# First tiles of an attention recurrence loaded turned, their bonus sums taken on TensorE, and TensorE's loop over token blocks written out

## The diff under test

- All four first tiles are loaded as r and k already turned, and as rows only k and v (two of three parts). early_turn, the copies from its banks and the separate loads of v are gone. DVE scales all four tiles in SBUF.
- The bonus sums are made from the scaled r and k: their product (POOL for tiles 0 to 2, DVE for tile 3) goes through four matmuls against a block matrix of u times w (`u_blk`), and ACT copies the eight sums per token. u comes as four rows, is placed by two matmuls, and is scaled by DVE. POOL makes the lower half of every diagonal, ACT the upper.
- All early state updates move to after the second hidden(); with them their DVE halves. The order of the weight chunks changes, and chunk 2 is loaded only after the early outputs.
- TensorE's loop over blocks 1 to 3 is a Python loop (written out); its `slot_begun` increments between waits are gone. The other engines keep their loops.
- The counts of warming matmuls change: 14 instead of 4 at the start, then 1, 1, 1, 2 instead of 2, 0, 3, 2, 3, 4.

```diff
 W1C = 2 * DM
-W1_ORDER = [(0, 0), (0, 1), (1, 0), (1, 1)] + [(m, c) for c in range(2, FT1 // 2) for m in range(2)]
+W1_ORDER = [(0, 0), (1, 0), (0, 1), (1, 1)] + [(m, c) for c in range(2, FT1 // 2) for m in range(2)]
 NW1 = len(W1_ORDER)
 W1_EARLY = 3
 RAW_SLOTS = 4
...
+WARM_FIRST, WARM_WAITS = 14, (1, 1, 1, 2)
+POOL_SETUP = 7
+POWERS_DONE, SETUP = 11, 13
...
@@ -215,7 +225,11 @@
         def added_of(i, j):
-            return ps[:, (6, 3, 7, 6)[j], 0:PAIRS * D]
+            return ps[:, 6 + j % 2, j // 2 * 256:j // 2 * 256 + PAIRS * D]
+
+        def ruk_bank(j):
+
+            return ps[:, 2 + j % 2, 0:H]
...
             def load_rk(i, j):
-                for half in range(2):
+                for half in (1, 0):
+                    if early(i) and half == 0:
+                        sp.wait_ge(gaps_zeroed[j], (2, 2, 1, 1)[j])
                     sp.dma_start(rk_of(i, j)[half * HB:half * HB + D].rearrange("p a n -> p (a n)"),
                                  rk[bass.ds(i, 1), half].rearrange("a d n -> (a d) n")).then_inc(
                                      ld_early_rk[j] if early(i) else ld_rk[j % 2], 16)
...
-                    sp.dma_start(mine[:, 0:2], rows[:, 0:2]).then_inc(ld_rkv[j], 16)
+                    sp.dma_start(mine[:, 1:3], rows[:, 1:3]).then_inc(ld_rkv[j], 16)
                     return
                 sp.dma_start(mine, rows).then_inc(ld_rkv[j % 2], 16)
...
             sp.wait_ge(init_dve, 1)
             sp.dma_start(w_col[HB:HB + D, 0, :], w_cols[1]).then_inc(ld_w, 16)
+            for j in range(J):
+                load_rk(j, j)
             load_rows(0, 0)
             load_rows(1, 1)
-            sp.wait_ge(gaps_zeroed[2], 1)
-            load_rk(2, 2)
+            load_w1(sp, 0)
             load_rows(2, 2)
             load_rows(3, 3)
-            load_v(0)
-            sp.wait_ge(gaps_zeroed[3], 1)
-            load_rk(3, 3)
-            for j in range(1, J):
-                load_v(j)
-            for n in range(RAW_SLOTS - 1):
-                load_w1(sp, n)
+            load_w1(sp, 1)
             for j in range(2):
                 sp.wait_ge(scores_done, j + 1)
+                sp.wait_ge(ruk_summed, j + 1)
                 load_rk(J + j, j)
-            sp.wait_ge(ruk_summed, J)
-            load_w1(sp, RAW_SLOTS - 1)
+            sp.wait_ge(early_y_done, J)
+            for n in range(2, RAW_SLOTS):
+                load_w1(sp, n)
+            sp.dma_start(u_all[:], u_row.partition_broadcast(P)).then_inc(u_laid, 16)
             sp.dma_start(gcol[:], g_ln).then_inc(ld_g, 16)
...
+            for j in range(2):
+                nc.gpsimd.memset(rkT[32:HB, j, 1], 0.0).then_inc(gaps_zeroed[j], 1)
...
-            pool.wait_ge(pool_ready, 2)
+            nc.gpsimd.memset(u_places[0:PAIRS], 0.0).then_inc(pool_ready, 1)
+            pool.wait_ge(pool_ready, 3)
+            nc.gpsimd.affine_select(out=u_places[0:PAIRS], in_=u_places[0:PAIRS], compare_op=ALU.not_equal, fill=1.0, base=-1,
+                                    pattern=[[1, PAIRS * H + 1]], channel_multiplier=-2 - H).then_inc(pool_ready, 1)
             nc.gpsimd.affine_select(out=ident[:], in_=ident[:], compare_op=ALU.not_equal, fill=1.0, base=0,
                                     pattern=[[1, P]], channel_multiplier=-1).then_inc(pool_ready, 1)
             nc.gpsimd.affine_select(out=causal[:], in_=causal[:], compare_op=ALU.is_gt, fill=0.0, base=0,
                                     pattern=[[1, C]], channel_multiplier=-1).then_inc(pool_ready, 1)
             nc.gpsimd.memset(minus_half[:], -0.5).then_inc(pool_ready, 1)
+            nc.gpsimd.memset(xT_flat[:, 640:640 + J * PAIRS * BLOCK], 0.0).then_inc(mixed_zeroed, 1)
+
+            def product_early(j):
+                pool.wait_ge(rkT_scaled, j + 1)
+                both = rk_of(j, j)[0:KR]
+                nc.gpsimd.tensor_tensor(product_of(j, j)[0:KR], both[:, 0], both[:, 1], ALU.mult).then_inc(product_done, 1)
...
+                if early(i):
+                    loaded(pool, 1, i, j)
...
-            for j in range(J):
-                products(j, j)
-            decayed(0, 0)
+            product_early(0)
+            product_early(1)
+            diagonal(0)
+            product_early(2)
+            diagonal(1)
             diagonal(2)
             diagonal(3)
-            decayed(1, 1)
             pool.wait_ge(w1_hi_done, 1)
             nc.gpsimd.tensor_tensor(win_lo[:, 0:W1C], raw(0), f32(win_hi[:, 0:W1C]), ALU.subtract).then_inc(w1_lo_done, 1)
-            for j in range(2, J):
+            for j in range(J):
                 decayed(j, j)
             pool.wait_ge(scores_done, J)
...
             act.wait_ge(warm_ready, 1)
             nc.scalar.activation(x2T_flat[32:HB, 1024:2048].rearrange("p (a n) -> p a n", n=P),
...
@@ -603,17 +615,17 @@
                 act.wait_ge(ruk_summed, j + 1)
                 if j == 0:
                     act.wait_ge(pool_ready, POOL_SETUP)
-                if j == 3:
-                    act.wait_ge(early_y_done, 1)
-                for half in range(j // 2, 2):
-                    for q in range(PAIRS):
-                        h = 2 * q + half
-                        last = nc.scalar.activation(attn_of(j, j)[half][:, q], ident[:], ACT.Identity,
-                                                    scale=ruk[:, j, h:h + 1])
-                    last.then_inc(diag_ready, 1)
+                for q in range(PAIRS):
+                    h = 2 * q + 1
+                    last = nc.scalar.activation(attn_of(j, j)[1][:, q], ident[:], ACT.Identity, scale=ruk[:, j, h:h + 1])
+                last.then_inc(diag_ready, 1)
+
+            def copy_ruk(j):
+                act.wait_ge(ruk_turned, j + 1)
+                nc.scalar.activation(ruk[:, j], ruk_bank(j), ACT.Copy).then_inc(ruk_summed, 1)
             def mixed(j):
-                act.wait_ge(ld_v[j], 16)
+                act.wait_ge(ld_rkv[j], 16)
...
+            k_decays()
+            copy_ruk(0)
             diagonal(0)
-            k_decays()
+            copy_ruk(1)
             diagonal(1)
             mixed(0)
+            copy_ruk(2)
+            copy_ruk(3)
             mixed(1)
             diagonal(2)
+            w1_hi(0)
+            mixed(2)
+            diagonal(3)
             early_hi(0)
-            mixed(2)
-            w1_hi(0)
-            diagonal(3)
             mixed(3)
             early_hi(1)
             early_hi(2)
@@ -778,10 +794,9 @@
                 dve.wait_ge(init_dve, count[0])
             link(nc.vector.memset(w_col[:], 1.0))
-            link(nc.vector.memset(u_all[:], 0.0))
-            nc.vector.memset(relu[:, 0:P], 0.0).then_inc(rows_zeroed, 1)
-            dve.wait_ge(rows_zeroed, 1)
-            link(nc.vector.memset(relu[0:1, 0:P], 1.0))
+            link(nc.vector.memset(u_blk[:], 0.0))
+            nc.vector.memset(rkT[32:HB, 0, 0], 0.0).then_inc(gaps_zeroed[0], 1)
+            nc.vector.memset(rkT[32:HB, 1, 0], 0.0).then_inc(gaps_zeroed[1], 1)
             link(nc.vector.memset(powers[:, :, 0:1], 1.0))
             dve.wait_ge(ld_w, 32)
...
-                if a == 0:
-                    dve.wait_ge(k_decayT_ready, 2)
-                dve.wait_ge(early_turned, a + 1)
-                last = nc.vector.tensor_tensor(rk_of(0, 0)[0:KR, a], ps[0:KR, a], flat_decay[:, a], ALU.mult)
-                if a:
-                    last.then_inc(rkT_scaled, 1)
+            dve.wait_ge(k_decayT_ready, 2)
             def scale(j):
-                if j < 2:
-                    dve.wait_ge(early_turned, 2 * j + 2)
-                    source = ps[0:KR, 2 * j:2 * j + 2]
-                else:
-                    loaded(dve, 0, j, j)
-                    source = rk_of(j, j)[0:KR]
-                nc.vector.tensor_tensor(rk_of(j, j)[0:KR], source, flat_decay, ALU.mult).then_inc(rkT_scaled, 1)
+                loaded(dve, 0, j, j)
+                mine = rk_of(j, j)[0:KR]
+                nc.vector.tensor_tensor(mine, mine, flat_decay, ALU.mult).then_inc(rkT_scaled, 1)
             def sum_ruk(i, j):
-                dve.wait_ge(ruk_done, i + 1)
+                dve.wait_ge(ruk_done, i - J + 1)
                 nc.vector.reduce_sum(ruk[:, j], product_of(i, j).rearrange("p (h d) -> p h d", d=D), AX_X).then_inc(
                     ruk_summed, 1)
-
-            scale_first(0)
             def w1_lo(n):
                 m, c = W1_ORDER[n]
@@ -836,13 +838,8 @@
                 dve.wait_ge(scores_done, i + 1)
                 dve.sem_inc(mask_begun, 1)
-                for half in range(2):
-                    if j < 2:
-                        dve.wait_ge(diag_ready, 2 * j + 1 + half)
-                    elif half:
-                        dve.wait_ge(diag_ready, j + 3)
-                    else:
-                        dve.wait_ge(diag_low_ready, j - 1)
+                for half in (0, 1) if j == 3 else (1, 0):
+                    dve.wait_ge((diag_low_ready, diag_ready)[half], j + 1)
```

(160 more changed lines are left out.)

18 lines of the change are left out of this document (4 added, 14 removed).

## The program it belongs to

```python
def _attn_ref(r, k, v, w, u):                      # 4 batches, 8 heads, 768 tokens, 48 wide
    state = zeros((B, H, D, D))
    for t in range(S):
        kt, vt, rt = k[:, :, t], v[:, :, t], r[:, :, t]
        cur = einsum('bhd,bhe->bhde', u[None] * kt, vt)
        y[:, :, t] = einsum('bhd,bhde->bhe', rt, state + cur)
        state = w[None, :, :, None] * state + einsum('bhd,bhe->bhde', kt, vt)
    return y
x = y as 3072 tokens x 384
h = maximum(x @ w_in, 0); x = (h * h) @ w_out      # 384 -> 2048 -> 384
h = x @ w_in2                                      # 384 -> 1024
solu = h * softmax(h); ln = (solu - mean) / sqrt(var + 1e-6) * g_ln
out = ln @ w_out2                                  # 1024 -> 384
```

## The kernel as it stood

| what | value |
|---|---|
| time, median of 3 (lowest to highest) | 668.15 us (667.0 to 668.38) |
| the profiled execution | 666.52 us, its span 664.7 us |
| PE busy | 660.0 us, 99% of the span |
| DVE, ACT, POOL busy | 429.6, 279.5, 191.1 us |
| granted TensorE clock | 1.0 |
| chain that ended last | PE 97%, ACT 1%, DVE 1% |
| DMA | 68.48 MB, 273 GB/s in the first fortieth of the span |

### Its profile

How to read it: one execution, slowest core, us unless ns; L and a number is a source line. 1 busy time by engine, 2 the same in 40 slices (tenths; PEclk the granted TensorE clock), 3 DMA queues, 4 the chain that set the end, 5 groups by cost and what they waited for, 6 DMA issues and landing times.

```text
span 664.7 us, 15061 instructions
## 1 busy us (share of the span) xinstructions
PE 660.0 (99%) x5692; PEld 562.4 (85%) x5692; DVE 429.6 (65%) x767; ACT 279.5 (42%) x450; POOL 191.1 (29%) x175
## 2 busy tenths in 40 slices
PE   8999999999999999999999999999999999999998
PEld 7888888888888888888888888888899999999998
DVE  7897864455454553554545443567798888888872
ACT  6645343332432333323423243444455555555552
POOL 7834450333314430334224000001122333232310
PEclk9999999999999999999999999999999999999999
DMA  8546630334123320343022020120244444444431
GB/s 273 158 125 200 179 96 1 85 89 113 50 71 93 85 83 0 86 111 119 16 82 87 25 88 1 56 72 33 95 151 151 160 162 159 150 150 150 150 119 48
DMA packets 46090, 68.48 MB, mean 103 GB/s; under 512 B 4897, under 2 KB 35106, under 8 KB 46050
## 3 DMA queue, kind: packets, MB, share of 16 engines
q1 hardware_dynamic: 44256, 63.20, 30.4%
q10 hardware_dynamic: 1794, 4.72, 2.4%
HBM read 47.72 MB, written 20.19 MB: 102 GB/s over the span
## 4 chain that ended last, share of the span: by engine, by line
PE 97%; ACT 1%; DVE 1%; DMA 0%; issue 0%; ACTq 0%; DVEq 0%
PE ps L1094 18%; PE ps L1096 18%; PE ps L1095 18%; PE ps L1295 15%; PE ps L1342 10%; PE ps L1348 5%; PE ps L1085 2%; PE ps L1086 2%; PE ps L1089 2%; PE ps L1130 2%; PE ps L1119 1%; PE ps L1209 1%; PE ps L1216 1%; PE ps L1101 1%; PE ps L1181 0%; ACT attn L611 0%
## 5 line engine op out<-in xcount | busy, mean ns | idle before, releaser
L928 DVE SCALAR_TENSOR_TENSOR ps<-ps,relus 128x512 f32<-128x512 f32 x96 | 67.0, 698 | 173.5 <-ACT relus L660 173.5
L660 ACT ACTIVATE relus<-ps 128x512 f32<-128x512 f32 x96 | 57.4, 597 | 237.8 <-PE ps L1096 234.2
L506 POOL TENSOR_TENSOR rkT<-rkT,decay 112x512 f32<-112x512 f32 x40 | 53.9, 1369 | 220.0 <-DMA rkT<-rk 219.4
L1094 PE MATMUL ps<-xT_hi,win_hi 128*128 128x512 f32 x270 | 105.1, 389 | 0.0
L1095 PE MATMUL ps<-xT_lo,win_hi 128*128 128x512 f32 x270 | 105.0, 389 | 0.0
L1096 PE MATMUL ps<-xT_hi,win_lo 128*128 128x512 f32 x270 | 105.0, 389 | 0.0
L1094 PE MATMUL ps<-g_hi,wout_hi 128*128 128x512 f32 x252 | 100.6, 399 | 0.0
L1096 PE MATMUL ps<-g_hi,wout_lo 128*128 128x512 f32 x252 | 98.2, 390 | 0.0
L1095 PE MATMUL ps<-g_lo,wout_hi 128*128 128x512 f32 x252 | 98.1, 389 | 0.0
L1295 PE MATMUL ps<-win_hi,xs 128*128 128x512 f32 x288 | 81.3, 391 | 0.0
L541 POOL TENSOR_TENSOR xs<-x2T,xs 128x384 fp32r<-128x384 f32 x24 | 24.4, 1017 | 167.2 <-ACT xs L705 167.2
(11 more groups left out here) (204 smaller groups left out, 1137.9 us busy)
## 6 DMA issues: line engine op xcount, KB each, us to landing
rkv<-tok SPq DMA_DIRECT2D x20, 576.0 KB, 4.9
ln_turned<-rkT SPq DMA_DIRECT2D x22, 512.0 KB, 2.7
rkT<-rk SPq DMA_DIRECT2D x40, 192.0 KB, 3.3
xT_hi<-ln_turned SPq DMA_DIRECT2D x44, 128.0 KB, 2.6
xT_lo<-ln_turned SPq DMA_DIRECT2D x44, 128.0 KB, 2.6
out<-rkv SPq DMA_DIRECT2D x24, 192.0 KB, 2.4
x_heads<-y_heads SPq DMA_DIRECT2D x40, 96.0 KB, 4.0
xT<-x_heads SPq DMA_DIRECT2D x20, 192.0 KB, 2.4
```

Of the source, the lines that this page charges most:

```text
L506: last = nc.gpsimd.tensor_tensor(mine, mine, decay[0:KR, a, :, HALF // 2:HALF // 2 + HALF].unsqueeze(2).to_broadcast([KR, PAIRS, 2, HALF]) ...
L660: nc.scalar.activation(relu, ps[:, HB0 + f % 2], ACT.Relu).then_inc(relu_done, 1)
L928: nc.vector.scalar_tensor_tensor(out=square, in0=square, scalar=0.0, in1=relu, op0=ALU.max, op1=ALU.mult).then_inc(square_done, 1)
L1094: nc.tensor.matmul(out_ap, w_hi, x_hi, start=first, stop=False)
```

## A guess before measuring

TensorE's dense matmul chain from the first hidden() on was taken to set the time. 668.15 - 2.9 (earlier start) + 0.4 (tile 0 update) + 0.4 (late rows) - 0.7 (increments) = 665.4 us, range 663.2 to 668.4.

## On the chip

The edit cost 1.4% of the run time.

The changed kernel took 676.16 us (median of 5, 675.09 to 677.72), the kernel before 667.86 us (median of 5, 666.43 to 668.38). The ratio is 1.0141, 95% interval 1.0127 to 1.0155: slower by 8.3 us or 1.4%. The forecast was 665.4 us.

What follows compares the result with a forecast made beforehand.

Steps and rivals of the forecast that it cites:

- the first hidden() was to start near 21.8 us: Prologue: DVE's scales, product and masks end near 20.2 us, outputs and copy take about 1.3 more; 2.9 us gained.
- TensorE's own turning of tiles not missed: Prologue: TensorE's removed turns do not count against the start, and POOL's diagonals end in time near 18 us.
- the way to lose: Prologue: fewer warming matmuls and long mask waits bring half clock, tile 4's rows come late; some 5 us, 670 us.
- The 2.9 us I promised: Prologue: the gain from the first hidden() starting near 21.8 us instead of 24.67 us.
- A charge of 0.4 us for the late rows of tile 4: Block 0: rows load only after tile 0's update, near 26.5 us, and are needed near 31.6 us; 0.4 us lost.
- The update of tile 0 in the dense chain, 0.4 us: Dense chain: tile 0's state update moves into it; its three neighbours took 1.22 us, so 0.4 us is lost.
- Removing the increments of a semaphore between the waits, worth 0.7 us: Slot entries: of 0.35 us issue wait at each of 20, perhaps 0.04 us is real and goes; 0.7 us gained.
- Writing the loop out brings nothing by itself: TensorE's blocks 1 to 3: slots of looped and unlooped blocks are equally far apart, so no gain.

## Afterwards

### Why the prediction was wrong

The prediction was 665.4 us, some 2.5 us faster; the kernel became 8.3 us slower. In the profiled executions (spans of 664.7 and 675.6 us, 10.9 us apart) the loss is 4.0 us in the prologue, 3.7 us from the first hidden(), where the dense chain begins, to the first slot (the attention of a tile inside that chain), and 3.25 us from the first slot to the last.

**The step that failed first: the first hidden() was to start near 21.8 us, paced by DVE's scales and masks, with TensorE's own turning of tiles not missed and nothing charged for TensorE.** It started at 28.64 us, later than the 24.67 us before. I gave the bonus sums on TensorE no price. Four matmuls with 8 moving columns (eight instructions) took 1.06 us at full clock, 1.87 us at half, each with its own load of 128 columns of weights (the eight loads took 1.78 of the 1.87 us), and there are four such groups. The scores of tile 3 share their banks and wait for the last sum, and all outputs stand behind those scores in TensorE's order. So TensorE itself became the chain from 15.7 us on: sums until 19.3, scores until 21.6, outputs until 28.0 us, the last three 1.43 us apart, where I had them keep step with the masks.

DVE would not have kept the forecast either. Its scales did end at 13.5 us as forecast, but by luck: they began at 6.50 us and not at 7.4, and took 7.0 us instead of 6.1. The product of tile 3 then took 2.56 us and ended at 16.2 us, not 14.6. The masks ended at 23.6 us, not 20.2, as those of tiles 2 and 3 waited 2.06 us for ScalarE's diagonal, which stands behind the copy of the last sum. No run moved the outputs back between the scores or took the sums off TensorE, so how much each of the two costs is not shown.

**The clock.** I named half clock only as the way to lose, together with late rows, and put that case at 670 us; both came, and it was 676. It came in every run of the changed kernel (mean granted clock 0.989 to 0.992), whereas most runs of the kernel before stand at 0.999 or 1.0. TensorE ran 26 matmul instructions from 15 to 20 us instead of 109, and it ran at 1.2 GHz from about 13.5 to 23.8 us. The turning that the change removed is not what is missing there, as it ran from 4.5 to 9.4 us. Missing are the outputs of tiles 0 and 1, which began at 14.62 and 17.70 us in the kernel before and now stand behind the scores of tile 3.

What half clock costs can be read in the kernel before with TensorE's loop written out and its increments removed, as its prologue has the same instructions. One execution with 6.9 us at half clock took 2.9 us longer from the first output to the first hidden(), 0.42 us for each, and started hidden() at 28.47 us. The changed kernel and a variant of it give 0.43: a start at 28.64 us with 10.3 us of half clock, and at 30.06 with 13.6 when weight chunks 2 and 3 are loaded earlier. An estimate for the changed kernel at full clock is then 24.2 us. With seven warming matmuls more the half clock fell to 3.4 us and the first hidden() came 2.0 us earlier in the profiled run, which gives 25.2 us, with more work in line; with eleven more it came at 28.85 us at 6.9 us of half clock, which gives 25.9. So half clock explains some 3 to 4.4 us by estimate, most of the 4.0 us against the kernel before or all of it. The 2.9 us I promised were missing even without it, for the sums, the order on TensorE and the late masks. Whole runs of the kernel before go the same way: 666.3 to 666.9 us at a mean clock of 0.999 to 1.0, 668.0 at 0.997, 670.2 at 0.995. No run here held full clock through the new prologue, so its true start at full clock stays an estimate. The Trainium skill, "TensorE: Matmul & The Clock Gate", Part 1, calls half rate the default and says that activity releases it; the two rates in this trace, 0.50 and 1.00, agree.

**A charge of 0.4 us for the late rows of tile 4.** The mechanism was right, the size was not: three waits of 2.9 us ahead of the first slot. I followed only the rows. The change also loads weight chunk 2 after the early outputs, so that ScalarE stands for it before the first relu, and everything it asks for later comes later: chunk 4 was asked for behind both tiles' rows and was in use 6.1 us later, 7.5 us after its time before. With the chunks early alone 1.9 us of waits stayed and the time was 676.19 us, with a start 1.4 us later. With the updates ahead of the first hidden() alone 1.5 us stayed, at 675.49 us. With the chunks early, the updates right behind the first hidden() and eleven more warming matmuls no wait stayed and the kernel took 671.05 us. Either cause by itself keeps block 0 waiting.

**The update of tile 0 in the dense chain, 0.4 us.** Right: with all waits gone, the stretch from the first hidden() to the first slot is 0.4 us longer than before.

**Removing the increments of a semaphore between the waits, worth 0.7 us.** Wrong. The kernel before with all increments removed and the loop written out shows the same 7.0 us of "issue" over 20 entries of weight loads, and took 667.58 us against 666.52. That idle time is hidden behind a running matmul.

**Writing the loop out brings nothing by itself.** For the kernel before it holds within about 1 us. For the changed kernel it is far off: with the loop put back it took 688.63 us, 12.5 us more. The two jumps back cost 12.6 us, with fetches of code in them, where the kernel before has neither. So writing out saved what the rest of the change would have lost, and without it the change would have been 22 us slower than the kernel before. Fetches alone do not stop it: the changed kernel, with straight code, made 12 of them from 180 to 320 us and had one stop of 0.3 us there. The Trainium skill, "Runtime: NRT & Kernel Launch", section "Instruction fetch mechanics", says that code is refilled in 16 KiB blocks and that a taken branch to a target outside the current two pages forces a fetch. The three fetches of 0.05 MB at the jump agree with the size of the blocks. The two pages do not fit the kernel before: TensorE's queue made 6 fetches from 100 to 180 us, about one pass, and none from 172 to 320 us, over both jumps back, so it held more than two. That the same loop is free in the kernel before and not here is most likely a matter of where it lies in those blocks, but no run moved the loop alone, so this is argued and not shown.

**What I did not have at all: stops in straight code.** The changed kernel stopped 2.2 us in its first slot, waiting for no engine and no data, with one fetch of code (0.02 MB) somewhere between 52 and 56 us, and two later slots took 14.96 and 14.57 us where most took 14.34. From the first slot to the last it took 341.06 us against 337.81, a loss of 3.25 us. The kernel with seven warming matmuls more took 338.13 us for this stretch, the one with early chunks, early updates and eleven more warming matmuls 338.22. So these stops come and go with code and timing around them, 0 to 3.3 us in the kernels here. What makes them stays open.

In sum, the main cause of the measured outcome is the start of block 0: TensorE, given the bonus sums in place of ScalarE's and DVE's work and with all outputs behind them in its order, falls to half clock for 10.3 us, begins its dense chain 4.0 us later and then waits 2.9 us for weights and rows that the change loads later. The waits are shown by experiment: with chunks and updates earlier they were gone. The cost of half clock is measured in the kernel before; its share of the 4.0 us is an estimate. The stops in the slots, 3.25 us, are measured, and their cause stays open. The run with chunks and updates earlier and eleven more warming matmuls, at 671.05 us, was 5.1 us faster than the changed kernel, and its profile has this gain from the waits (3.2 us) and from stops in straight code that did not come (2.8 us), not from the start. The start, 28.85 against 24.67 us, is 4.2 of the 5.1 us by which its span is still longer than that of the kernel before.

### What to carry to other kernels

Before work is moved to the engine that sets the end, price each small matmul by its load of weights and by its place in that engine's order, and see which dense work leaves the stretch or moves behind something: here the outputs of the first tiles had stood where the clock then fell. When a load moves behind a wait, follow what the in-order engine that needs it will ask for next, as one late chunk delayed all later ones. And after any change to the code ahead of a loop, look at its jumps back: compare the distance between the same landmarks in neighbouring passes, and the fetches of code in them.

### What the runs showed of the hardware

- A loop that ran without any gap in one kernel cost 5.5 and 7.1 us at its two jumps back in another with the same body. From 180 to 320 us 16 fetches of code (0.26 MB) ran where the other kernel had none, and the stops of about 2 us came with a fall to half clock (0.72 granted from 186 to 190 us, matmuls of 512 columns 0.43 us apart at 188.6 us, against 0.23).
- Matmuls with 112 rows, 128 stationary and 8 moving columns took 0.13 us per instruction at full clock (eight in 1.06 us), and the scores beside them, with 48 rows and 128 moving columns, 0.07 us (16 in 1.16 us). So few moving columns saved nothing there.
- DVE and POOL took longer beside each other. DVE's scale of 112x1024 took 1.23 us by itself, then 2.09, then 3.42 us for two. POOL's product of 112x512 took 1.27, 2.18 and 1.26 us for tiles 0, 1 and 2, all with DVE busy, so what decides which of the two gives way is not shown.
- The same prologue instructions, from the first output to the first hidden(), took 10.05 us at full clock and 12.95 us with 6.9 us at half clock, 0.42 us for each.
